# Attention values two blocks later, and two weight loads moved forward

## What was changed

In the loop's tiles, the first batch's values (O) move from block 11 to block 13, its other steps staying where they are; all steps of the second batch move two blocks later. In the first tile the load of the turned probabilities comes one block earlier for both batches. At the start of the program, the first two of the 16 weight blocks of w1 (512 KB each) are issued among the loads of q, k and v, in place of behind all of them: block 0 ahead of the q and k of group 3 and the values of groups 2 and 3, block 1 ahead of the values of group 3.

```diff
-    ATTENTION_AT = [{offset: 0, offset + 12: 1} for offset in (2, 4, 6, 8, 11)]
-
-    FIRST_ATTENTION_AT = [{8: 0, 19: 1}, {10: 0, 20: 1}, {12: 0, 22: 1}, {14: 0, 24: 1}, {17: 0, 27: 1}]
+    ATTENTION_AT = [{2: 0, 16: 1}, {4: 0, 18: 1}, {6: 0, 20: 1}, {8: 0, 22: 1}, {13: 0, 25: 1}]
+
+    FIRST_ATTENTION_AT = [{8: 0, 19: 1}, {10: 0, 20: 1}, {12: 0, 22: 1}, {13: 0, 23: 1}, {17: 0, 27: 1}]
...
                 load_qk(sp, 0, g)
                 if g > 0:
                     load_v(sp, 0, g - 1)
+                if g > 1:
+                    load_w1(g - 2)
             load_v(sp, 0, GROUPS - 1)
-            for f in range(W1_AHEAD):
+            for f in range(GROUPS - 2, W1_AHEAD):
                 load_w1(f)
```

## What the kernel has to compute

```python
# q, k, v: (8 batches, 8 heads, 576, 64); attention inside chunks of 64 tokens
scores = 1 / np.sqrt(64) * np.matmul(q_c, k_c.transpose(0, 1, 2, 4, 3))
scores = scores - np.max(scores, axis=-1, keepdims=True)
attn = np.exp(scores)
attn = attn / (np.sum(attn, axis=-1, keepdims=True) + 1e-09)
out = np.matmul(attn, v_c)
x = out.transpose(0, 2, 1, 3).reshape(4608, 512)
# first MLP, 512 -> 2048 -> 512
h = x @ w_in
x = np.where(h > 0.0, h, np.exp(np.minimum(h, 0.0)) - 1.0) @ w_out
# second MLP, 512 -> 1536 -> 512
gate = 1.0 / (1.0 + np.exp(-(x @ w_gate)))
return (gate * (x @ w_val)) @ w_out2
```

## The kernel as it stood

| what | before |
|---|---|
| median of 3 executions | 1687.36 us (1686.24 to 1688.17) |
| the profiled execution's own time | 1689.28 us |
| its span | 1687.5 us |
| TensorE products busy | 1670.3 us (99%) |
| VectorE busy | 817.0 us (48%) |
| ScalarE busy | 490.5 us (29%) |
| GpSimd busy | 314.7 us (19%) |
| granted TensorE clock, mean of the span | 0.998 |
| chain that ended last: TensorE | 90% |
| the same: transfers | 2% |

### Its profile

One profiled execution on the slowest core, in us unless ns is written; L12 is line 12 of the kernel. 1 busy time (PEld: TensorE's weight loads), 2 busy tenths in 40 slices (PEclk: granted clock), 3 DMA queues, 4 the chain that ended last, 5 costly groups with the idle time before them and its releaser, 6 DMA issues.

```text
span 1687.5 us, 25841 instructions
## 1 busy us (share of the span) xinstructions
PE 1670.3 (99%) x10174; PEld 1463.1 (87%) x10174; DVE 817.0 (48%) x1285; ACT 490.5 (29%) x854; POOL 314.7 (19%) x263
## 2 busy tenths in 40 slices
PE   8999999999999999999999999999999999999999
PEld 7878878788787878888899999999999999999998
DVE  4656455645546464544345444334435434444433
ACT  4432322322232322322331232232233233123222
POOL 4444323222313220001201031031031003003000
PEclk9999999999999999999999999999999999999999
DMA  8235443342424341101285445445446444544541
GB/s 318 101 119 181 141 158 129 126 150 98 168 97 155 112 152 62 50 25 63 87 312 206 174 184 216 156 155 225 175 175 226 158 168 176 204 174 174 188 154 37
DMA packets 53617, 258.64 MB, mean 153 GB/s; under 512 B 5312, under 2 KB 13504, under 8 KB 42176
## 3 DMA queue, kind: packets, MB, share of 16 engines
q1 hardware_dynamic: 42048, 241.19, 38.9%
q10 hardware_dynamic: 11520, 16.78, 3.0%
HBM read 202.38 MB, written 55.57 MB: 153 GB/s over the span
## 4 chain that ended last, share of the span: by engine, by line
PE 90%; DVE 4%; issue 2%; ACT 2%; DMA 2%; ACTq 1%; SPq 0%; POOL 0%; DVEq 0%
PE banks L855 56%; PE banks L957 31%; PE banks L827 1%; PE banks L810 1%; DMA probs_T<-probs_scratch 1%; DVE act L677 1%; ACT act_hi L485 1%; DVE act L668 1%; ACT act L479 1%; DMA raw<-in_w 1%; PE banks L885 1%; ACTq L451 0%; DVE rowsum L626 0%; DVE expd L619 0%; DVE expd L639 0%
## 5 line engine op out<-in xcount | busy, mean ns | idle before, releaser
L957 PE MATMUL banks<-x_op,ring 128*128 128x384 f32 x3024 | 533.1, 335 | 0.0
L957 PEld LDWEIGHTS banks<-x_op,ring 128*128 128x128 f32 x3024 | 526.2, 188 | 4.9 <-issue 0.6
L855 PE MATMUL banks<-x_hi,weights 128*128 128x512 f32 x1128 | 350.1, 392 | 8.6 <-DMA probs_T<-probs_scratch 8.6
L855 PE MATMUL banks<-act_hi,weights 128*128 128x512 f32 x1152 | 358.1, 392 | 0.0
L855 PE MATMUL banks<-wo,a_ring 128*128 128x512 f32 x1296 | 300.9, 390 | 0.0
L855 PEld LDWEIGHTS banks<-wo,a_ring 128*128 128x128 f32 x1296 | 242.8, 188 | 49.2
L855 PEld LDWEIGHTS banks<-x_hi,weights 128*128 128x128 f32 x1128 | 209.7, 188 | 55.4 <-issue 10.0
L855 PEld LDWEIGHTS banks<-act_hi,weights 128*128 128x128 f32 x1152 | 215.0, 188 | 46.8 <-DVE act_lo L679 2.1
L691 DVE TENSOR_TENSOR u<-first_product,banks 128x384 f32<-128x384 f32 x144 | 79.8, 554 | 311.0 <-PE banks L957 310.9
L855 PE MATMUL banks<-act_lo,weights 128*128 128x512 f32 x576 | 224.4, 390 | 0.0
L855 PE MATMUL banks<-x_lo,weights 128*128 128x512 f32 x564 | 219.6, 389 | 0.0
(11 more groups left out here) (70 smaller groups left out, 962.2 us busy)
## 6 DMA issues: line engine op xcount, KB each, us to landing
ring<-gv_scratch SPq DMA_DIRECT2D x72, 1792.0 KB, 7.4
gv_scratch<-prep_parts SPq DMA_DIRECT2D x24, 896.0 KB, 4.2
qk_in<-in_qk SPq DMA_DIRECT2D x36, 512.0 KB, 5.6
v_rows<-in_v SPq DMA_DIRECT2D x36, 256.0 KB, 5.8
y_scratch<-stage SPq DMA_DIRECT2D x9, 1024.0 KB, 4.9
y_in<-y_scratch SPq DMA_DIRECT2D x6, 1536.0 KB, 11.0
raw<-in_w SPq DMA_DIRECT2D x16, 512.0 KB, 10.1
probs_scratch<-squares ACTq DMA_DIRECT2D x16, 512.0 KB, 2.6
```

What stands on the lines that cost most here:

```text
L855: last = nc.tensor.matmul(dst, stationary, moving, start=start and j == 0, stop=stop and j == 2)
L957: last = nc.tensor.matmul(dst, w_parts[:, a, :], x_parts[:, b, :], start=BEGINS[j] and k == 0 and i == 0, stop=k == KH - 1 and i == 2, ski ...
```

## Measured

New time over old: 0.9939, so faster.

| | before | after |
|---|---|---|
| median of 4 executions | 1687.76 us (1686.24 to 1689.24) | 1677.22 us (1676.73 to 1679.02) |
| ratio, after to before | | 0.9939, 95% interval 0.9925 to 0.9952 |
| span of the profiled execution | 1687.5 us | 1675.7 us |
| TensorE products busy | 1670.3 us | 1667.7 us |
| share of TensorE in the chain that ended last | 90% | 98% |

The account below looks back on a forecast made before the run. The prediction took TensorE, busy for 99% of the span, to bound the kernel, so only its gaps and the slow products after them could be won. It summed 1687.4 - 8.6 - 0.8 - 2.0 = 1676.0 us, range 1672.5 to 1681.

Parts of the forecast that it names:

- The main term: In the loop over the first MLP's tiles, all six TensorE waits for the attention probabilities go: 8.6 us.
- The slow products behind a wait: Value products run slowly after a wait in the first MLP's loop, 1.70 us against 1.09; 0.6 to 1 us gained.
- The opening's term: At the program's start, the first weights land over 2 us sooner, shortening TensorE's 2.26 us idle time; 2 us gained.
- The danger from the second batch: Shifted, it misses its landing or delays rounding the next x, some 2.5 us in seven tiles: 1694 us; slower: 0.03.
- the sum of 11.4 us: Whole kernel: the forecast's gains together, 8.6 us of waits, 0.8 of slow products and 2.0 at the start.

## Looking back

### Why the prediction was right, and where its terms were off

**The main term was right.** The forecast took away all of TensorE's waits for the attention probabilities in the loop over the tiles, 8.6 us, by giving the first batch's values two blocks more of cover. This is the main cause of the measured 10.5 us: with only the loop's table of block numbers changed the kernel took 1678.78 us against 1688.39, a ratio of 0.9941, and the whole change has 0.9939. Between the scores of tile 2 and those of tile 7 the changed kernel is 10.99 us faster; the waits there were 7.95 us and are gone. One reading was off: not all six waits were the first batch's. The sixth, of 0.67 us, was the second batch's ahead of the loop, where the cover does nothing; it was 0.61 us with the loop's table changed alone and is gone with the whole change, which also loads one block earlier there.

**Why it was the first batch that waited, the forecast did not say.** Both batches had the same spacing in blocks, so the spacing was not the reason. In tiles 2 to 6, and not in tiles 1 and 7, GpSimd's subtraction of 2.40 us for the second MLP's weights ran beside VectorE's act_lo (the low parts of a block's values), which then took 2.25 us in place of 0.69; ScalarE's queue, in which the load stands behind that block's work, issued the load 5.0 us behind its store in place of 3.4 to 3.6. A store of 1 MB of the same GpSimd piece was issued 2.7 us ahead of the load and cost it little: it landed in 2.8 to 3.0 us, against 2.8 in tiles 1 and 7. With GpSimd's piece held back until the load had landed and no block moved, act_lo took 0.69 us, the waits of tiles 2 to 6 fell from 7.95 to 0.7 us, and the kernel took 1680.17 us against 1687.76. The two extra blocks do not take this delay away, they cover it. With the load moved one block earlier in place of the values, the kernel took 1685.91 us: the load was issued 1.45 us sooner after its store, but only 1.25 us behind the 1 MB store, landed in 3.5 to 3.9 us, and the waits kept 7.05 of 7.95 us.

**The slow products behind a wait were sized too small.** The forecast gave them 0.6 to 1 us, from the one row of value products that took 1.70 in place of 1.09 us. In the profiled executions they were worth 3.0 us (10.99 - 7.95), 1.8 of them in one tile. The row read was not typical: behind the wait in tile 2 the granted clock was 0.50 from 242 us on for over 3 us, so the large products after the value products ran slow as well, and that tile gave 3.59 us for a wait of 1.76. Behind the other four waits the clock stayed at 1.00, and the tiles gave some 0.3 us above their waits. So the 1.8 us are what one execution shows: with the load moved earlier no wait, not one of 2.01 us, was followed by a lower clock, and the profiled execution of the kernel before was 1.5 us slower than its median.

**The opening's term was sized too large.** The forecast counted 2 us for the weights' earlier landing, by an idle time of TensorE of 2.26 us. That was one late execution: in four others with the old opening the same idle time was 1.08 to 1.36 us, and the weights were rounded at 13.48 to 13.76 us in place of 14.67. Held against the late one, they were rounded 2.94 us sooner (11.73 us) and the first projections did start 1.97 us sooner, at 17.52 us; but TensorE had stood idle for 0.84 us just ahead, the granted clock was 0.50 from 17 to 20 us, as in the old opening, and the projections took 2.06 us in place of 1.47, so that 1.06 us were left at group 2's values (0.7 to 1.1 us against the other four). With seven idle products put into that gap, in one execution, the clock stayed at 1.00 and these values came 2.22 us sooner still, some 1.5 us of it for the added products. What the opening gives in the total isn't resolved: the first values of the tile ahead of the loop start at 69.62 to 70.91 us in five executions with the old opening and at 68.94 us in the changed kernel, and the times with and without the new opening, 1677.22 and 1678.78 us, have overlapping intervals against the kernel before.

**The danger from the second batch was small but real.** The strongest way to the other side was that the shifted second batch misses its own landing in seven tiles. It did so in one: tile 1 has a new wait of 0.8 us and is 1.11 us longer. There the second batch's load was issued 0.17 us behind a store of 896 KB of GpSimd's work and took 5.0 us to land, where 2.7 to 3.0 are usual in the loop of that kernel. The shift was needed: with the first batch's values moved alone the kernel took 1693.66 us, since the second batch's scores then come one block behind and TensorE stood 1.5 us in each of seven tiles (10.7 us) until ScalarE had freed the banks that both batches use.

So the sum of 11.4 us was near the 11.8 us between the two profiled spans partly by luck: 2 us too little behind the waits, 1 us too much in the opening and the 1.1 us lost in tile 1 nearly cancelled. Between the medians it was 10.5 us, 0.9 less than the sum.

### What to carry to other kernels

When two stages with the same spacing behave differently, look at what runs beside the one that is late, down to instructions on other engines that take longer than their median: here one VectorE instruction in each of five tiles, of 2.25 us in place of 0.69, led to five waits of TensorE. A wait can be covered (values two blocks later, 1678.78 us) or its cause moved (GpSimd's piece later, 1680.17 us); covering needs room behind, here the second batch's shift. A TensorE wait may cost twice its length if the granted clock falls behind it, so count waits one by one, not from a single row, and look at a second execution before a size is taken from one.

### What the runs showed of the hardware

- VectorE's act_lo, which subtracts two operands in SBUF, began 0.69 us into GpSimd's subtraction and ended 0.54 us behind its end (231.62 + 2.25 against 230.93 + 2.40), about its usual 0.69 us of work after GpSimd was done: it looks held, not slowed. The Trainium skill, in "SBUF — State Buffer", section "SBUF: two separate sides", says that VectorE instructions with two SBUF inputs and GpSimd instructions that read SBUF share a pair of ports that the first to start keeps for its whole length. The trace agrees: 2.25 us beside GpSimd's subtraction, which reads SBUF, and 0.69 us without it.
- TensorE's granted clock fell from 1.00 to 0.50, 1.2 of 2.4 GHz, behind a wait of 1.76 us in one tile (and stayed there for over 3 us), and did not fall behind waits of 1.68, 1.46, 1.63 and 1.42 us in the next four, nor behind one of 2.01 us in the run with the earlier load, where the value products behind it took 1.16 us. The length of a wait alone did not tell which would cost more.
- Four loads of 128 KB took 1.76 us to issue and landed in 2.8 us with no large store near, 1.92 and 2.8 to 3.0 us when their issue began 2.7 us behind that of a store of 1 MB, and 3.1 and 3.5 to 3.9 us when it began 1.2 us behind. Issued 0.16 us behind a store of 896 KB they landed in 4.9 to 5.1 us.
